# A token mixer with experts: the second network works in the experts' sorted order, and its first block begins inside the last expert tile

## The diff under test

The gate is no longer multiplied into the rows: it enters as the scale of the exponential (with the maximum multiplied by it) and as a third factor in the product of hidden row and exponential. The second network takes its blocks by rank in the experts' order; three words for each rank (slot, token, gate) are laid in HBM by 36 indirect scatters of 128 records of 16 bytes and read back in one transfer. Results leave by an indirect scatter to token rows, issued by GpSimd. The first three blocks lie in the first 9 tiles, so that their gathers need not wait for the last tile. TensorE takes the last tile's down in two halves among the first steps of the second network, and the filler is gone.

```diff
@@ GpSimd @@
-            def gather_block(t, ahead=()):
-                gather(t, 0, y_slot, pos_row, t, rows, idx_ok[1], rows_in, gated, ahead)
+            def gather_block(t, src=y_slot, ahead=()):
+                gather(t, 2, src, by_rank[:, :, SLOT], t, rows, idx_ok[1], rows_in, t_full, ahead)
+
+            def scatter_block(t):
+
+                if later(t):
+                    eng.wait_ge(stored, 16 * t)
+                eng.tensor_copy(idx[:, 3:4], by_rank[:, :, TOKEN][:, col(t)]).then_inc(out_idx_ok, 1)
+                eng.wait_ge(out_idx_ok, t + 1)
+                eng.wait_ge(res_ok, t + 1)
+                eng.sem_inc(gather_go, 1)
+                eng.indirect_dma_start(out=out, out_offset=bass.IndirectOffsetOnAxis(ap=idx[:, 3:4], axis=0),
+                                       in_=res[:, :], in_offset=None).then_inc(stored, 16)
+
+            def store_ranks(cs):
+
+                for c in cs:
+                    eng.indirect_dma_start(out=rank_rec, out_offset=bass.IndirectOffsetOnAxis(ap=rank_u[:, c:c + 1], axis=0),
+                                           in_=rec[:, c, :], in_offset=None).then_inc(rank_stored, 16)
...
-            with eng.Fori(1 + len(cuts), MIN_TILES) as t:
+            eng.wait_ge(rec_ok, 4)
+            eng.wait_ge(rank_ok, 1)
+            first = 1 + len(cuts)
+            for part in range(3):
+                gather_tile(first + part)
+                store_ranks(range(part * BLK // 3, (part + 1) * BLK // 3))
+            with eng.Fori(first + 3, MIN_TILES) as t:
                 gather_tile(t)
...
-            eng.wait_ge(rows_laid, 32)
-            gather_block(0, [(y_stored[h], used * 16) for h in range(2)])
-            with eng.Fori(1, BLK) as t:
-                gather_block(t)
+            eng.wait_ge(ranks_in, 16)
+            safe = y_slot[0:SAFE_TILES * W, :]
+            gather_block(0, safe, [(y_stored[h], 16 * (SAFE_TILES + 1)) for h in range(2)])
+            for t in range(1, AHEAD):
+                gather_block(t, safe)
+            gather_block(AHEAD, y_slot, [(y_stored[h], used * 16 + 16) for h in range(2)])
+            scatter_block(0)
+            with eng.Fori(1, BLK - AHEAD) as t:
+                gather_block(t + AHEAD)
+                scatter_block(t)
+            for t in range(BLK - AHEAD, BLK):
+                scatter_block(t)
+            eng.wait_ge(stored, 16 * BLK)
@@ TensorE @@
             def expert_tile(t):
+                down_tile(t)
                 up_tile(t)
                 tile_transposed(t + 1)
-                down_tile(t)
...
             eng.wait_ge(w_split, 8)
-            keep_warm(bank12[:, 0, :], 36)
-            for h in range(2):
-                eng.wait_ge(y_ok[h], used)
+            eng.wait_ge(xT_lo_ok[0], used)
             rows_transposed(0)
+            down_tile(used, [0])
             up(0)
             rows_transposed(1)
-            solu_block(0)
+            down_tile(used, [1])
+            up(1)
+            hid_transposed(0)
+            rows_transposed(2)
+            for h in range(2):
+                eng.wait_ge(y_ok[h], used + 1)
+            down(0)
@@ ScalarE @@
-            eng.dma_start(by_pair(pos_tok), pos_u[:, :].rearrange("p (m j) -> p m j", j=J)).then_inc(pos_stored, 16)
-            eng.dma_start(by_pair(gate_tok), gate[:, :].rearrange("p (m j) -> p m j", j=J)).then_inc(pos_stored, 16)
...
+            with eng.Fori(2, half_way) as t:
                 expert_tile(t)
-            used = last_tiles(eng, MIN_TILES - 1, expert_tile)
+            eng.wait_ge(rank_stored, 16 * BLK)
+            eng.dma_start(by_rank[:, :, :], rank_rec.rearrange("(t p) w -> p t w", p=P)).then_inc(ranks_in, 16)
+            with eng.Fori(half_way, MIN_TILES - 1) as t:
+                expert_tile(t)
+            used = last_tiles(eng, MIN_TILES - 1, last_tile)
...
                 eng.activation(res[:, :], y_bank[0], ACT.Copy).then_inc(res_ok, 1)
-                eng.wait_ge(res_ok, t + 1)
-                eng.dma_start(o_v[t] if isinstance(t, int) else o_v[ds(t, 1)].squeeze(0), res[:, :]).then_inc(stored, 16)
...
-                eng.activation(hid[:, :], h_all(t), ACT.Exp, bias=n_max[:, :],
+                eng.activation(hid[:, :], h_all, ACT.Exp, scale=gate_of(t), bias=g_max[:, :],
                                accum_out=e_sum[:, :]).then_inc(hexp_ok, 1)
...
             rows_hi(0)
+            y_out(used, [0])
             rows_hi(1)
             exp_hid(0)
+            y_out(used, [1])
             normalise(0)
@@ VectorE @@
             cut_up_lo(1, [0])
+            link(eng.tensor_tensor(place_v, onehot_v, delta.unsqueeze(2).broadcast_to([P, E, BLK]), ALU.mult))
+            link(eng.tensor_reduce(rank_f, place.rearrange("p (e c) -> p c e", c=BLK), X, ALU.add))
+            eng.tensor_tensor(rank_u[:, :], pos_f, rank_f, ALU.subtract).then_inc(rank_ok, 1)
             tile_lo(0)
...
-            def gate_rows(t):
-                eng.wait_ge(rows_in, 16 * t + 16)
-                if later(t):
-                    eng.wait_ge(t_full, t)
-                eng.tensor_scalar(rows_g[:, :], rows[:, :], gate_row[:, col(t)], None, ALU.mult).then_inc(gated, 1)
...
-                eng.tensor_reduce(n_max[:, :], h_all(t), X, ALU.max, negate=True).then_inc(hmax_ok, 1)
+                eng.tensor_reduce(n_max[:, :], h_all, X, ALU.max, negate=True).then_inc(umax_ok, 1)
+                eng.wait_ge(umax_ok, t + 1)
+                eng.tensor_tensor(g_max[:, :], n_max[:, :], gate_of(t), ALU.mult).then_inc(hmax_ok, 1)
...
-                eng.tensor_tensor(hid[:, :], h_all(t), hid[:, :], ALU.mult).then_inc(hid_ok, 1)
+                eng.scalar_tensor_tensor(out=hid[:, :], in0=h_all, scalar=gate_of(t), in1=hid[:, :],
+                                         op0=ALU.mult, op1=ALU.mult).then_inc(hid_ok, 1)
```

More of the change, by code:

```diff
@@ L86, in attention_moe_solu_kernel @@
     NEWTON = 3
+    REC = 4
+    SLOT, TOKEN, GATE = 0, 1, 2
+    AHEAD = 3
+    SAFE_TILES = (AHEAD * P - 1) // W + E
+    assert SAFE_TILES <= MIN_TILES
     k_turn = {c: c for c in range(NP)}
@@ L105, in attention_moe_solu_kernel @@
     y_slot = nc.dram_tensor("y_slot", [TILES * W, DM], F32).ap()
-    pos_tok = nc.dram_tensor("pos_tok", [N], U32).ap()
-    gate_tok = nc.dram_tensor("gate_tok", [N], F32).ap()
+    rank_rec = nc.dram_tensor("rank_rec", [N, REC], U32).ap()
     ctx = ExitStack()
@@ L151, in attention_moe_solu_kernel @@
         logits = sb("logits", [P, BLK, E])
-        gate = sb("gate", [P, BLK])
-        pos_u = sb("pos_u", [P, BLK], U32)
+        rec = sb("rec", [P, BLK, REC], U32)
+        rank_u = sb("rank_u", [P, BLK], U32)
         perm_u = sb("perm_u", [P, COLS], U32)
@@ L158, in attention_moe_solu_kernel @@
         fresh_i = sb("fresh_i", [1, TILES + 2], I32)
-        pos_row = sb("pos_row", [P, BLK], U32)
-        gate_row = sb("gate_row", [P, BLK])
-        idx = sb("idx", [P, 2], U32)
+        by_rank = sb("by_rank", [P, BLK, REC], U32)
+        idx = sb("idx", [P, 4], U32)
         KB = R * POOL * D * 4
@@ L220, in attention_moe_solu_kernel @@
         pos_f = carve(BLK)
+        rank_f = carve(BLK)
         pos_i = carve(BLK).bitcast(I32)
@@ L280, in attention_moe_solu_kernel @@
         d_next[0] = D_AT
-        rows = small("rows", [P, DM])
-        rows_g = small("rows_g", [P, DM])
+        rows = at("rows", [P, DM], QR_AT + WB)
+        assert QB >= WB + DM * 4
+        hid = small("hid", [P, FF])
         rowsT_hi = small("rowsT_hi", [P, KD, P], F32R)
         rowsT_lo = small("rowsT_lo", [P, KD, P], F32R)
-        hid = small("hid", [P, FF])
         hid_n = small("hid_n", [P, FF])
+        assert d_next[0] == D_AT + 4 * (2 * DM + 2 * KD * W)
         hidT_hi = small("hidT_hi", [P, KF, P], F32R)
@@ L291, in attention_moe_solu_kernel @@
         n_max = sb("n_max", [P, 1])
+        g_max = sb("g_max", [P, 1])
         e_sum = sb("e_sum", [P, 1])
@@ L368, in attention_moe_solu_kernel @@
         perm_ok = sem("perm_ok")
-        pos_ok = sem("pos_ok")
-        pos_stored = sem("pos_stored")
-        rows_laid = sem("rows_laid")
+        rec_ok = sem("rec_ok")
+        rank_ok = sem("rank_ok")
+        rank_stored = sem("rank_stored")
+        ranks_in = sem("ranks_in")
         w_in_in = sem("w_in_in")
@@ L398, in attention_moe_solu_kernel @@
         rows_in = sem("rows_in")
-        gated = sem("gated")
         t_full = sem("t_full")
@@ L409, in attention_moe_solu_kernel @@
         res_ok = sem("res_ok")
+        out_idx_ok = sem("out_idx_ok")
         stored = sem("stored")
+        umax_ok = sem("umax_ok")
         hmax_ok = sem("hmax_ok")
@@ L451, in last_tiles, with gate_of @@
             return used
[L453 to L459, removed]
+        h_all = bank12[:, :, :].rearrange("p a f -> p (a f)")
+        def gate_of(t):
+            return by_rank[:, col(t), GATE].bitcast(F32)
         xT_bank = [bank0[:, :], bank7]
@@ L584, in _ @@
                 ins.then_inc(consts_ok, 1)
```

(98 more changed lines are left out.)

## What the kernel has to compute

```python
def _moe_ref(x, modality_id, w_gate, modality_bias, w1, w2):
    logits = x @ w_gate + modality_bias[modality_id]
    e_idx = np.argmax(logits, axis=1)
    ...
    for e in range(E):
        mask = e_idx == e
        h = np.maximum(x[mask] @ w1[e], 0.0)
        out[mask] = gate_w[mask, None] * (h @ w2[e])

def _moe2_ref(x, w_in, w_out, g_ln):
    h = x @ w_in
    h_max = np.max(h, axis=-1, keepdims=True)
    e = np.exp(h - h_max)
    sm = e / (np.sum(e, axis=-1, keepdims=True) + 1e-09)
    solu = h * sm
    ...
    ln = (solu - mu) / np.sqrt(var + 1e-06) * g_ln
    return ln @ w_out
```

## Baseline

| | before |
|---|---|
| time, median of 3 | 1145.88 us (1138.98 to 1150.66) |
| span of the profiled execution | 1143.0 us |
| PE busy | 1065.5 us (93%) |
| DVE busy | 551.5 us (48%) |
| ACT busy | 374.6 us (33%) |
| POOL busy | 250.5 us (22%) |
| mean granted TensorE clock | 0.982 of full |
| first expert product, last expert product, first second-network product | 233.1, 677.0, 687.2 us |

### One profiled run, no edit

The page is one execution under the profiler, slowest core; times in us unless marked ns, Lnnn a source line. Parts: engine busy times, 40 slices in busy tenths (PEclk is TensorE's granted clock), DMA queues, the critical chain, the costliest instruction groups (busy, mean ns, idle before and its releaser), DMA issues.

```text
span 1143.0 us, 20305 instructions
## 1 busy us (share of the span) xinstructions
PE 1065.5 (93%) x7414; PEld 927.2 (81%) x7414; DVE 551.5 (48%) x1378; ACT 374.6 (33%) x608; POOL 250.5 (22%) x237
## 2 busy tenths in 40 slices
PE   2699898299999999999999998999999999999997
PEld 1588787189999999999999986888888888888886
DVE  2466567741124111211421116776677677677674
ACT  2365564222123122112421112433333333333342
POOL 1798850435241000100110001000100100100100
PEclk9999999589999999999999999999999999999999
DMA  9999921393115111111111001111111111111110
GB/s 238 205 221 269 285 109 75 146 350 121 37 37 203 45 45 37 55 46 46 37 45 56 28 29 38 46 37 46 46 37 46 46 37 46 45 38 37 47 35 28
DMA packets 40422, 97.67 MB, mean 85 GB/s; under 512 B 7488, under 2 KB 7488, under 8 KB 39872
## 3 DMA queue, kind: packets, MB, share of 16 engines
q1 hardware_dynamic: 19648, 48.76, 15.1%
q10 hardware_dynamic: 14816, 28.98, 6.7%
q0 software_dynamic: 5920, 19.40, 5.9%
HBM read 64.59 MB, written 32.54 MB: 85 GB/s over the span
## 4 chain that ended last, share of the span: by engine, by line
PE 90%; DVE 3%; DMA 2%; POOL 1%; issue 1%; ACT 1%; SPq 1%; ACTq 0%; POOLq 0%; DVEq 0%
PE bank L871 6%; PE bank L872 6%; PE bank L873 6%; PE bank L888 6%; PE bank L887 6%; PE bank L892 6%; PE bank L956 6%; PE bank L937 6%; PE bank L932 6%; PE bank L957 6%; PE bank L961 6%; PE bank L933 6%; PE bank L762 4%; PE bank L736 3%; PE bank L747 3%; PE bank L947 3%
## 5 line engine op out<-in xcount | busy, mean ns | idle before, releaser
L1411 DVE SCALAR_TENSOR_TENSOR reluT_lo<-bank,reluT_hi 128x512 fp32r<-128x512 f32 x76 | 51.9, 690 | 312.5 <-ACT reluT_hi L1140 310.7
L871 PE MATMUL bank<-xT_hi,w_hi 128*128 128x256 f32 x608 | 173.0, 285 | 1.6 <-DVE xT_lo L1404 1.6
L872 PE MATMUL bank<-xT_lo,w_hi 128*128 128x256 f32 x608 | 172.9, 284 | 0.0
L873 PE MATMUL bank<-xT_hi,w_lo 128*128 128x256 f32 x608 | 172.9, 284 | 0.0
L887 PE MATMUL bank<-w_hi,reluT_hi 128*128 128x512 f32 x304 | 120.0, 395 | 0.0
L871 PEld LDWEIGHTS bank<-xT_hi,w_hi 128*128 128x128 f32 x608 | 117.6, 193 | 2.7 <-issue 2.0
L888 PE MATMUL bank<-w_lo,reluT_hi 128*128 128x512 f32 x304 | 118.5, 390 | 0.0
L872 PEld LDWEIGHTS bank<-xT_lo,w_hi 128*128 128x128 f32 x608 | 117.6, 193 | 0.7
L873 PEld LDWEIGHTS bank<-xT_hi,w_lo 128*128 128x128 f32 x608 | 117.6, 193 | 0.0
L956 PE MATMUL bank<-wout_hi,hidT_hi 128*128 128x512 f32 x288 | 115.1, 400 | 0.8 <-ACT hidT_hi L1205 0.8
L932 PE MATMUL bank<-win_hi,rowsT_hi 128*128 128x512 f32 x288 | 112.3, 390 | 1.5 <-ACT rowsT_hi L1198 1.5
(11 more groups left out here) (189 smaller groups left out, 1942.0 us busy)
## 6 DMA issues: line engine op xcount, KB each, us to landing
raw<-in_moe_w_dram SPq DMA_DIRECT2D x6, 2048.0 KB, 7.7
y_slot<-y_res ACTq DMA_DIRECT2D x38, 256.0 KB, 2.0
k_raw<-in_k_dram SPq DMA_DIRECT2D x12, 768.0 KB, 21.2
q_raw<-in_q_dram SPq DMA_DIRECT2D x64, 144.0 KB, 13.1
v_raw<-in_v_dram SPq DMA_DIRECT2D x8, 1152.0 KB
x_tok<-x_pair ACTq DMA_DIRECT2D x4, 2304.0 KB, 11.4
out_dram<-res ACTq DMA_DIRECT2D x36, 256.0 KB, 2.0
y_slot<-zero_row SPq DMA_DIRECT2D x1, 3584.0 KB, 33.7
```

Source lines behind the costliest of these rows:

```text
L871: eng.matmul(hT_bank[g][:, f % 2, :], w1_hi[:, c, chunk], xT_hi[:, c, :], start=(c == 0), stop=False)
L872: eng.matmul(hT_bank[g][:, f % 2, :], w1_hi[:, c, chunk], xT_lo[:, c, :], start=False, stop=False)
L873: last = eng.matmul(hT_bank[g][:, f % 2, :], w1_lo[:, c, chunk], xT_hi[:, c, :], start=False, stop=(c == KD - 1))
```

## Forecast, written ahead of the run

TensorE was taken to set the end, PE being 93% of the span; -13.7 us at the seam plus 1.9 us of added costs gave -11.8, so 1145.9 becomes 1134.1 us, between 1127 and 1142.

## On the chip

New time over old: 0.9965, so close to no change.

| | before | after |
|---|---|---|
| time, median of 20 | 1143.95 us | 1140.91 us |
| ratio to before | 1 | 0.9965, 95% interval 0.9948 to 0.9982 |
| span of the profiled execution | 1143.0 us | 1142.0 us |
| PE busy | 1065.5 us | 1060.4 us |
| POOL busy | 250.5 us | 333.3 us |

A forecast was written before the change was run, and what follows sets the result against it.

The forecast's parts named there:

- the seam: Between last expert products and the second network's first hidden-row transposes: 25.5 us shrink to 11.8 us, taking off 13.7 us.
- the term for the last store: At the kernel's end: the last result leaves by an indirect transfer, 3.3 us instead of 2.0, adding 1.3 us.
- The multiply for the maximum: In the last block's chain of maximum, exponential and normalisation: one tiny multiply adds 0.2 us.
- the rank arithmetic ahead of the first tile: Before the first expert tile: two VectorE operations, mostly inside an idle stretch, add 0.4 us.
- The 36 record scatters: On GpSimd, 12 behind each of three gathers: about 1 us each, inside waits of up to 19.7 us.
- The rival of 1197 us: Record scatters each hold GpSimd 3.4 us, twelve take 41 us, 21 us late three times; slower by over 1%: 0.10.

## Looking back

### Why the prediction was wrong

**The direction was right, the size was not.** Forecast was 1134.1 us, a gain of 11.8 us, with 0.47 for a gain of more than 1% and 0.43 for what came, a time within 1% of the kernel before. Measured were 1140.91 us and a ratio of 0.9965, a gain of 4.0 us. The time lies inside the range of 1127 to 1142 us, near its upper end.

**The main cause: the gain at the seam came in full and most of it was given back in the tail, above all to GpSimd's closing DRAIN.** The seam (the stretch from the expert layer's last products to the second network's first down product) became 14.1 us shorter, the tail (from the second last block's transposes to the end) 11.5 us longer. Every engine ends its program with a DRAIN, an instruction of its own; GpSimd's took 7.2 us in the kernel before, 6.1 of them behind its last work, where it lay 40 us ahead of the end, and 7.6 us in the changed kernel, where GpSimd issues the last store and waits for it, so that its DRAIN (1134.18 to 1141.78) is the last thing that happens in a span of 1142.0. With the last result block stored by ScalarE instead, where GpSimd's DRAIN is over 5.1 us before the end, the kernel took 1130.51 us, 0.9892 of the kernel before (0.9859 to 0.9924), 8.4 us less than the changed kernel. With GpSimd's wait for the last landing taken over by ScalarE the tail was 1.9 us shorter in the trace; the ratio, 0.9945 (0.9922 to 0.9968), does not stand clear of the changed kernel's.

**The step that failed** is the term for the last store: "the last result leaves by an indirect transfer, 3.3 us instead of 2.0, +1.3". As a price of the transfer that came out near, +1.5 in the trace, but partly by luck: 3.3 us was the gather's time from issue to landing, and the scatter's is 2.8; the rest is 0.8 us between the end of ScalarE's copy and the start of GpSimd's scatter, which no term held. What was not priced is that the engine which issues the last transfer also has to close its program behind it. The whole term is 9.1 us (1.5 + 7.6), not 1.3. The profile before held a hint: its chain of waits ended with ScalarE's copy and the transfer behind it, so an end on another engine was something that no row had priced. The busy table could not have told it, since a DRAIN is not counted as busy.

**The seam was sized right.** 13.7 us were forecast: of the 25.5 us between the last expert product and the first transposes of hidden rows, 11.8 us of ups and row transposes had to remain, and the rest, filler and waiting, would go. The traces show 14.1 us less between the first expert product and the first down product of the second network. With the seam alone put back the kernel took 1154.1 us, 14.4 us more by the ratios, and was slower than the kernel before; up to 1.6 of these come from a wait and a slower clock that the rebuilt seam has and the kernel before has not.

**The multiply for the maximum** was put at 0.2 us in the last chain. TensorE's last wait went from 2.82 to 2.97 us, as forecast, but behind that wait the granted clock fell from 2.4 to 1.2 GHz in the profiled run, and the last block's transposes and products took 9.6 us instead of 7.2, for which the forecast had no term. With 12 products of no use in that wait the clock held, the stretch took 7.2 us again, and the ratio was 0.9932 (0.9906 to 0.9958). All four profiles of kernels with the change and that wait left open have the fall, two profiles of the kernel before have not. That 0.15 us more of waiting makes the difference is argued from these six profiles; no run varied the wait alone. The Trainium skill warns of this in "TensorE: Matmul & The Clock Gate", section "Why this matters for your kernels": gaps between bursts of products bring the throughput down in the middle of a kernel. This case's traces agree: behind the wait of 2.97 us the clock row reads 0.50 of full.

**The costs on VectorE and GpSimd** were near nothing. 0.4 us were put down for the rank arithmetic ahead of the first tile; from the permutation being ready to the first expert product it is 11.6 us before and 11.5 after. The 36 record scatters took 0.97 us of GpSimd each (median) and started about 1.3 us apart, GpSimd's waits for TensorE in the expert loop shrank from 281.9 to 233.8 us in total, and TensorE waited for no gathered tile because of them. The rival of 1197 us, scatters that hold GpSimd for a whole transfer, did not happen: GpSimd went on to the next scatter 1.3 us after the one before, while an indirect transfer landed 2.8 to 3.4 us after its issue (medians of the scatters of results and of the gathers). The Trainium skill says in "Perfetto Trace Analysis", section "DMA Instruction — SWDGE (GPSIMD)": what the profiler shows of such an instruction ends with the making of its descriptors, not with the moving of data. The trace agrees: the scatters of results show 1.00 us on GpSimd against 2.8 us to landing (medians).

The corrected sum: -14.1 for the seam, +0.1 for the last chain of maximum, exponential and normalisation, +1.5 for the store, +7.6 for the DRAIN, +1.1 to +2.3 for the clock where it falls. That is -3.8 to -2.6 us, beside a measured -4.0 (-5.9 to -2.1).

### What to carry to other kernels

Before work moves to an engine that had finished early, look at how long that engine takes to close its program, in the raw records if the page does not count it; what lay hidden 40 us before the end becomes the end. Keep the last transfer off GpSimd, or at least let another engine wait for its landing: even the latter took 1.9 us off the tail in the trace here. And price a wait of TensorE by the products that follow it too: 0.15 us more of waiting went with 1.1 to 2.3 us of slower products.

### What the runs showed of the hardware

- GpSimd's closing DRAIN ended 6.1 us after the end of GpSimd's last indirect transfer work in three profiles of kernels without the change (74 indirect transfers), and 7.5 to 7.6 us after it in two with the change (145 and 146) where it was entered during that work. Where GpSimd first waited for the landing, the DRAIN took 7.6 us from there (three profiles, 146 transfers). Its end goes by the end of that work and not by the landing: it came 5.9 us after the landing in one profile and 7.8 us in another. It was longer in the kernels with more indirect transfers, but no run varied their number alone. ScalarE's closing DRAIN took 8 ns when it came last.
- The granted clock fell to 1.2 GHz behind waits of TensorE of 2.97 and 2.98 us in the last block in four profiles of four and behind one of 3.8 us, and did not fall behind waits of 2.7 and 2.8 us; while it was down, a product took 0.43 us instead of 0.23. A single long wait is not the only thing that goes before a fall: in five of the eight profiles the clock also fell for 3.4 to 10.2 us between 99 and 126 us, in the attention part, with no wait of TensorE over 1.3 us from 85 us on.
- An indirect scatter of 128 rows of 2 KB to HBM landed 2.8 us after its issue (median), sooner than the gather of as many rows (3.3).
